# The third and fourth chunk's inverses made as one, and a new order of the opening

## The diff under test

`blk`, `inv` and `inv_tmp` become one tensor each with a dimension of two. `invert(2, 2)` makes the inverses of the third and fourth window (numbers 2 and 3) with one set of instructions, each over both halves; `inverted(n)` says at what count of the semaphore the inverse of window n is done. The other windows' inverses are made one by one as before. The order of the opening is rewritten on the DMA queue's engine, TensorE, ScalarE and VectorE: windows 2 and 3 now go step by step beside each other. ScalarE's copy to the single `uvT` also waits for the last window's read. Of the DMA queue's order, which the diff leaves out, the loads of bk and uv of the sixth window (number 5), of w3's row of blocks 10 and the second early split's pass come earlier, and the stores of the last two folds stand behind the loads of x.

```diff
@@ -129,9 +129,9 @@
         bk_row = [sb(f"bk_row{h}", [P, X, 2, D]) for h in range(2)]
         n10 = [sb(f"n10{x}", [P, X, BLK]) for x in range(4)]
         diag = sb("diag", [P, X, BLK])
-        blk = [sb(f"blk{h}", [P, BLK, BLK]) for h in range(2)]
-        inv = [sb(f"inv{h}", [P, BLK, X]) for h in range(2)]
-        inv_tmp = sb("inv_tmp", [P, BLK, X])
+        blk = sb("blk", [P, 2, BLK, BLK])
+        inv = sb("inv", [P, 2, BLK, X])
+        inv_tmp = sb("inv_tmp", [P, 2, BLK, X])
         inv_unit = sb("inv_unit", [P, BLK, X])
         invT = [sb(f"invT{h}", [P, X, BLK]) for h in range(2)]
         x_row = [sb(f"x_row{h}", [P, X, D]) for h in range(2)]
@@ -242,6 +242,10 @@
         def kept(q):
 
             return slice(DP * q, DP if q == 0 else E)
+
+        def inverted(n):
+
+            return (2 * BLK - 1) * (n + 1 if n < 2 else 3 if n < OPENING else n)
 
         def window_steps(n):
             return n + 1 < WINDOWS, n + 2 < WINDOWS
...
@@ -646,37 +650,39 @@
             for t in clears:
                 nc.gpsimd.memset(t[:], 0.0).then_inc(cleared, 1)
             pool.wait_ge(unit_turned, 1)
-            STEPS = 2 * (BLK - 1)
-
             def clear(n):
                 at = 2 * (n - OPENING)
                 pool.wait_ge(z_made, n + 1)
-                pool.wait_ge(solve, (STEPS + 1) * (n + 1))
+                pool.wait_ge(solve, inverted(n))
                 wait(pool, azk_cleared, at)
                 nc.gpsimd.memset(azk[n % 2][DP:P, :, 0, :], 0.0).then_inc(azk_cleared, 1)
                 pool.wait_ge(azk_cleared, at + 1)
                 nc.gpsimd.memset(azk[n % 2][0:DP, :, 1, :], 0.0).then_inc(azk_cleared, 1)
 
-            def invert(n):
-                at = (STEPS + 1) * n
-                x, mine = blk[n % 2], inv[n % 2]
-                wait(pool, inverse_turned, n - 1)
+            def invert(n, count=1):
+
+                at = inverted(n) - (2 * BLK - 1)
+                halves = slice(n % 2, n % 2 + count)
+                x, mine = blk[:, halves], inv[:, halves]
+                wait(pool, inverse_turned, n + count - 2)
                 wait(pool, azk_cleared, 2 * (n - OPENING))
-                nc.gpsimd.tensor_copy(mine[:], inv_unit[:]).then_inc(solve, 1)
-                pool.wait_ge(lanes_filled, n + 1)
+                nc.gpsimd.tensor_copy(mine, inv_unit[:].unsqueeze(1).broadcast_to([P, count, BLK, X])).then_inc(solve, 1)
+                pool.wait_ge(lanes_filled, n + count)
                 for j in range(BLK - 1, 0, -1):
                     lo = j // 4
-                    tmp = inv_tmp[:, 0:j, lo:X]
+                    shape = [P, count, j, X - lo]
+                    tmp = inv_tmp[:, 0:count, 0:j, lo:X]
                     pool.wait_ge(solve, at + 1)
-                    nc.gpsimd.tensor_tensor(tmp, x[:, j, 0:j].unsqueeze(2).broadcast_to([P, j, X - lo]),
-                                            mine[:, j:j + 1, lo:X].broadcast_to([P, j, X - lo]),
-                                            ALU.mult).then_inc(solve, 1)
+                    nc.gpsimd.tensor_tensor(tmp, x[:, :, j, 0:j].unsqueeze(3).broadcast_to(shape),
+                                            mine[:, :, j:j + 1, lo:X].broadcast_to(shape), ALU.mult).then_inc(solve, 1)
                     pool.wait_ge(solve, at + 2)
-                    nc.gpsimd.tensor_tensor(mine[:, 0:j, lo:X], mine[:, 0:j, lo:X], tmp, ALU.add).then_inc(solve, 1)
+                    nc.gpsimd.tensor_tensor(mine[:, :, 0:j, lo:X], mine[:, :, 0:j, lo:X], tmp, ALU.add).then_inc(solve, 1)
                     at += 2
 
-            for n in range(OPENING + 1):
-                invert(n)
+            invert(0)
+            invert(1)
+            invert(2, 2)
+            invert(OPENING)
             for n in range(OPENING, WINDOWS):
                 clear(n)
                 if n + 1 < WINDOWS:
@@ -1080,43 +1086,43 @@
             cross(4)
             turn_rows(3)
             multiply_w3(4, 3)
-            make_u0(2)
             turn_w(5)
             make_z(3)
+            multiply_w3(5, 0)
+            turn_w3(6)
+            multiply_w3(5, 1)
+            multiply_w3(5, 2)
+            make_u0(2)
+            make_u0(3)
             make_x1(2)
-            multiply_w3(5, 0)
+            make_x1(3)
             make_u1(2)
-            multiply_w3(5, 1)
+            make_u1(3)
             turn_uv(2)
-            multiply_w3(5, 2)
+            turn_uv(3)
             add_state(2)
             multiply_w3(5, 3)
             make_read(2)
-            turn_w3(6)
+            multiply_w3(6, 0)
+            add_state(3)
             make_y(2)
             turn_state(2)
-            multiply_w3(6, 0)
+            make_read(3)
             turn_rows(4)
-            multiply_w3(6, 1)
-            make_u0(3)
-            make_z(4)
-            make_x1(3)
-            multiply_w3(6, 2)
-            make_u1(3)
-            multiply_w3(6, 3)
-            turn_uv(3)
-            turn_w3(7)
-            add_state(3)
-            multiply_w3(7, 0)
-            make_read(3)
-            multiply_w3(7, 1)
             make_y(3)
             turn_state(3)
+            make_z(4)
+            turn_ar(5)
+            multiply_w3(6, 1)
+            turn_w3(7)
+            multiply_w3(6, 2)
+            turn_bk(5)
+            multiply_w3(6, 3)
+            multiply_w3(7, 0)
+            cross(5)
+            multiply_w3(7, 1)
             multiply_w3(7, 2)
-            turn_ar(5)
             multiply_w3(7, 3)
-            turn_bk(5)
-            cross(5)
             for n in range(OPENING, WINDOWS):
                 one, two = window_steps(n)
                 if OPENING < n and one:
@@ -1206,6 +1212,7 @@
 
             def copy_uvT(n):
                 act.wait_ge(turned_uv, n + 1)
+                wait(act, read_made, n)
                 nc.scalar.copy(uvT[0:E], its_both(n)[0:E].rearrange("e (x s) -> e x s", x=X)).then_inc(uvT_copied, 1)
 
             def place_state(n):
@@ -1366,28 +1373,28 @@
             copy_blocks(4)
             copy_rows(3)
             round_fold(4)
-            copy_u(2, 0, u0_made, u0_copied)
             copy_x(3)
             reset(3)
+            copy_w3(6)
+            copy_u(2, 0, u0_made, u0_copied)
+            copy_u(3, 0, u0_made, u0_copied)
             copy_u(2, 1, u1_made, u1_copied)
+            copy_u(3, 1, u1_made, u1_copied)
             copy_uvT(2)
+            round_split(1)
             place_state(2)
             round_fold(5)
-            copy_w3(6)
+            copy_uvT(3)
+            place_state(3)
             copy_state(2)
             copy_rows(4)
-            copy_u(3, 0, u0_made, u0_copied)
-            round_split(1)
+            copy_state(3)
             copy_x(4)
-            copy_u(3, 1, u1_made, u1_copied)
+            copy_r(5)
+            copy_w3(7)
             round_fold(6)
-            copy_uvT(3)
-            copy_w3(7)
-            place_state(3)
-            copy_state(3)
-            copy_r(5)
+            round_x(0)
             round_fold(7)
-            round_x(0)
             for n in range(OPENING, WINDOWS):
                 one, two = window_steps(n)
                 if OPENING < n and one:
@@ -1476,15 +1483,15 @@
                 dve.wait_ge(blocks_copied, 2 * n + 1)
                 dve.wait_ge(masked_ak, 2 * n + 1)
                 if n >= 2:
-                    dve.wait_ge(solve, (2 * BLK - 1) * (n - 1))
-                nc.vector.transpose(blk[n % 2][:], diag[:].rearrange("i x j -> i j x").unsqueeze(2).broadcast_to(
+                    dve.wait_ge(solve, inverted(n - 2))
+                nc.vector.transpose(blk[:, n % 2], diag[:].rearrange("i x j -> i j x").unsqueeze(2).broadcast_to(
                     [P, BLK, 4, X])).then_inc(lanes_filled, 1)
 
             def turn_inverse(n):
-                dve.wait_ge(solve, (2 * BLK - 1) * (n + 1))
+                dve.wait_ge(solve, inverted(n))
                 wait(dve, u1_made, n - 1)
                 nc.vector.transpose(invT[n % 2][:].rearrange("i x (y r) -> i y r x", r=4),
-                                    inv[n % 2][:].rearrange("l i y -> l y i")).then_inc(inverse_turned, 1)
+                                    inv[:, n % 2].rearrange("l i y -> l y i")).then_inc(inverse_turned, 1)
 
             def add_x1(n):
                 dve.wait_ge(x1_made, n + 1)
@@ -1672,30 +1679,30 @@
             mask_read(1)
             scale_bk(4)
             scale_y(1)
-            turn_inverse(2)
             mask_ak(4)
-            fill_lanes(4)
             scan(5)
-            add_x1(2)
             rest_of_fold(4)
             invert_decay(5, 0)
+            turn_inverse(2)
+            turn_inverse(3)
+            fill_lanes(4)
+            add_x1(2)
+            add_x1(3)
             invert_decay(5, 1)
             new_state(2)
+            rest_of_split(1)
             rest_of_fold(5)
             mask_read(2)
+            new_state(3)
             scale_y(2)
-            turn_inverse(3)
-            add_x1(3)
```

(18 more changed lines are left out.)

## The program it belongs to

```python
for t in range(S):
    y[:, :, t] = np.einsum('bhd,bhde->bhe', rt, state)
    Sa = np.einsum('bhde,bhe->bhd', state, at)
    state_decay = state * wt[:, :, None, :] - np.einsum('bhd,bhe->bhde', Sa, bt)
    state = state_decay + np.einsum('bhd,bhe->bhde', vt, kt)
...
x = y as (tokens, 320)
h = (x @ w1) * (x @ w2) @ w3
x = h @ w_out
h = np.maximum(x @ w_in, 0.0)
return h * h @ moe2_w_out
```

## Where the time went without the edit

| | before |
|---|---|
| time, median of 3 | 1058.69 us |
| the profiled execution's own time | 1060.74 us |
| its span | 1059.0 us |
| TensorE busy | 1023.2 us (97%) |
| VectorE busy | 634.7 us (60%) |
| ScalarE busy | 419.7 us (40%) |
| GpSimd busy | 486.1 us (46%) |

### One profiled run, no edit

The page is one execution under the profiler, slowest core; times in us unless marked ns, Lnnn a source line. Parts: engine busy times, 40 slices in busy tenths (PEclk is TensorE's granted clock), DMA queues, the critical chain, the costliest instruction groups (busy, mean ns, idle before and its releaser), DMA issues.

```text
span 1059.0 us, 27606 instructions
## 1 busy us (share of the span) xinstructions
PE 1023.2 (97%) x11008; PEld 880.8 (83%) x11008; DVE 634.7 (60%) x1005; ACT 419.7 (40%) x796; POOL 486.1 (46%) x1573
## 2 busy tenths in 40 slices
PE   5998989999999999999999999999999999999998
PEld 5786768779898888898888898888988888897797
DVE  6876366777875656666567566467567555442333
ACT  3453434454543343443344343334434234332332
POOL 4777755527447346346346355355365364200000
PEclk8997999999999999999999999999999999999999
DMA  9953556756886764757665757756648744555552
GB/s 177 188 127 65 155 132 170 197 165 203 226 234 178 170 150 126 180 145 180 151 157 131 176 140 202 150 134 155 160 125 217 154 117 132 154 169 184 166 170 75
DMA packets 267390, 169.05 MB, mean 160 GB/s; under 512 B 199680, under 2 KB 229376, under 8 KB 267264
## 3 DMA queue, kind: packets, MB, share of 16 engines
q1 hardware_dynamic: 267264, 167.29, 62.7%
HBM read 141.03 MB, written 26.21 MB: 158 GB/s over the span
## 4 chain that ended last, share of the span: by engine, by line
PE 79%; DVE 4%; ACT 2%; issue 1%; ACTq 0%; DVEq 0%
PE aside L866 31%; PE moe_bank L953 16%; PE moe_bank L938 8%; PE both L830 3%; PE both L730 3%; PE both L768 3%; PE both L840 2%; PE both L844 2%; PE both L760 2%; PE both L811 2%; PE both L743 1%; PE both L819 1%; PE both L793 1%; PE both L853 1%; PE both L716 1%
## 5 line engine op out<-in xcount | busy, mean ns | idle before, releaser
L671 POOL TENSOR_TENSOR inv_tmp<-blk,inv 128x60 f32<-128x60 f32 (+24 forms) x744 | 209.5, 282 | 358.4 <-DVE blk L1480 301.4
L675 POOL TENSOR_TENSOR inv<-inv,inv_tmp 128x60 f32<-128x60 f32 (+24 forms) x744 | 237.4, 319 | 58.3
L953 PE MATMUL moe_bank<-v_ring,h_hi 128*128 128x320 f32 x768 | 175.3, 315 | 0.0
L866 PE MATMUL aside<-x2T_hi,w_ring 128*128 128x512 f32 x480 | 148.0, 405 | 4.4 <-DVE h_lo L1548 4.3
L866 PE MATMUL aside<-xT_hi,w_ring 128*128 128x512 f32 x480 | 148.2, 406 | 2.2 <-DVE h_lo L1548 1.5
L1558 DVE SCALAR_TENSOR_TENSOR aside<-aside,left 128x512 f32<-128x512 f32 x96 | 66.9, 697 | 122.0 <-ACT left L1258 122.0
L953 PEld LDWEIGHTS moe_bank<-v_ring,h_hi 128*128 128x128 f32 x768 | 128.0, 188 | 3.9
L1548 DVE TENSOR_TENSOR h_lo<-aside,h_hi 128x512 fp32r<-128x512 f32 x144 | 97.4, 677 | 49.7 <-ACT h_hi L1250 49.0
L1250 ACT CAST h_hi<-aside 128x512 fp32r<-128x512 f32 x144 | 84.7, 588 | 94.9 <-DVE aside L1558 49.6
L953 PE MATMUL moe_bank<-v_ring,h_lo 128*128 128x320 f32 x384 | 118.6, 309 | 0.0
L1258 ACT ACTIVATE left<-aside 128x512 f32<-128x512 f32 x96 | 57.4, 598 | 117.3 <-PE aside L866 117.3
(11 more groups left out here) (151 smaller groups left out, 1604.2 us busy)
## 6 DMA issues: line engine op xcount, KB each, us to landing
w_ring<-gate_rows SPq DMA_DIRECT2D x40, 640.0 KB, 4.6
w_ring<-win_rows SPq DMA_DIRECT2D x40, 640.0 KB, 4.1
v_ring<-wout_rows SPq DMA_DIRECT2D x80, 320.0 KB, 3.1
v_ring<-fold_rows SPq DMA_DIRECT2D x48, 320.0 KB, 4.2
gate_rows<-w_ring SPq DMA_DIRECT2D x8, 640.0 KB, 6.4
win_rows<-w_ring SPq DMA_DIRECT2D x8, 640.0 KB, 4.4
wout_rows<-v_ring SPq DMA_DIRECT2D x16, 320.0 KB, 5.9
stage<-in_moe_w SPq DMA_DIRECT2D x8, 512.0 KB
```

What stands on the lines that cost most here:

```text
L671: nc.gpsimd.tensor_tensor(tmp, x[:, j, 0:j].unsqueeze(2).broadcast_to([P, j, X - lo]), mine[:, j:j + 1, lo:X].broadcast_to([P, j, X - lo]) ...
L675: nc.gpsimd.tensor_tensor(mine[:, 0:j, lo:X], mine[:, 0:j, lo:X], tmp, ALU.add).then_inc(solve, 1)
L866: last = nc.tensor.matmul(bank(use), w, x, start=n == 0, stop=n == len(terms) - 1)
L953: last = nc.tensor.matmul(bank(f"o{s}")[:, 0:M], h[at % RING][:, s * P:(s + 1) * P], weights[:, rest * M:(rest + 1) * M], start=f == 0 and ...
```

## Measured

The kernel needs nearly the same time, 0.48% less.

The changed kernel takes 1054.51 us (median of 11 runs) beside 1058.83 us of the kernel before (11 runs too). The ratio is 0.9952, with a 95% interval of 0.9937 to 0.9968: 5.1 us less, 3.4 to 6.7. Two of the eleven runs of the changed kernel took 1661 us (granted clock 0.56) and 4444 us (1.00), for a reason that no trace shows; ratio and interval go by the other nine, from 1051.90 to 1057.39 us with a median of 1054.33. The profiled execution has a span of 1055.6 us, where that of before had 1059.0; it is the longest of the nine, at 1057.39 us.

The account below looks back on a forecast made before the run. GpSimd's inverses were taken to bound the opening before about 146 us. Shorter wait 1.5, short idles -1.5, wait for x 1.5 and clock 2.5 sum to 4 us won, with 1054.5 us predicted, range 1049 to 1059.5.

Parts of the forecast that it names:

- The inverses bound the opening, one taking 24.5 us: Before about 146 us, GpSimd's inverses follow each other without a gap and bound the kernel, 24.5 us each.
- A second inverse adds about 6.5 us: In the pair on GpSimd, instruction time is mostly fixed, so a second inverse adds about 6.5 us instead of 24.5.
- The fifth inverse near 130 us: With the pair ending near 103 us, the fifth inverse comes near 130 us instead of 142.8.
- Fillers of 8 us shrink the wait from 4.3 to 2 or 3 us: TensorE's wait at line 768: work put ahead takes 8 us, so 4.3 us shrinks to 2 or 3.
- 1.5 us of short idles come back in the paired steps: Behind that wait, two chunks run dependent steps with hardly a filler, costing about 1.5 us of short idles.
- The output some 8 us earlier, the wait for x away: Fourth chunk's output, before at 136.30 us, comes some 8 us earlier; the wait for the experts' first x goes, 1.5 us.
- The clock gives 2.5 us: TensorE's clock, granted at 0.57 from 100 to 110 us, recovers: up to 4 us possible, 2.5 taken.
- the sum: The forecast gain in the opening: 1.5 - 1.5 + 1.5 + 2.5 = 4 us.
- the first term: The 1.5 us gained from TensorE's shorter wait at line 768.
- the last two: The 1.5 us from the wait for the experts' first x, and the 2.5 us from the clock.

## Review

### Why the prediction was right

Forecast were 1054.5 us and a faster kernel; measured were 1054.51 us and a ratio of 0.9952 (0.9937 to 0.9968). The main cause of the gain is that GpSimd makes the third and fourth inverse in 30.2 us, where one after the other they took 47.2 (69.93 to 117.15 us), so that the fourth is there at 101.1 us instead of 118.4. That brings the fourth chunk's output from 136.3 to 126.0 us and the first expert product from 145.7 to 139.8. With the new order but the two inverses made one by one the kernel took 1.0091 of the time before (TensorE stood 18.1 us ahead of the fourth chunk's u0); so the pair is worth 14.7 us within this order, give or take 3. With the pair in the old order it took 1.0079 (13.3 us ahead of the third chunk's u0). Neither half wins; together they do.

Step by step:

- *The inverses bound the opening, one taking 24.5 us.* Right, though GpSimd's own steps follow at 24.2 and 23.5 us; the fifth's turn, from which the 24.5 was read, came 1.7 us after its last sum. With single inverses and an order that took the 4.3 us wait at the third chunk's u0 away (0.3 us left), the time was 1.0008 (0.9995 to 1.0021): the wait came back as 3.4 us at the fourth chunk's u0, with the clock granted at 0.51 in the 10 us behind.
- *A second inverse adds about 6.5 us.* Right: 30.2 us for the pair, from its first product to its last sum, against 23.7 for the third alone in the kernel before (69.93 to 93.68 us). The steps of 152 elements took 442 and 507 ns, those of 76 before 313 and 347. The Trainium skill, GPSIMD Engine Reference, section 3.1 Elementwise, lists the dispatch of each instruction as a term beside the cost per element; the trace agrees that there is a fixed part, and here it is the larger one, as 8 elements took 204 ns and 76 took 313.
- *The fifth inverse near 130 us.* Right for GpSimd, which had it at 127.9 us (141.1 before); VectorE turned it at 134.2 (142.8 before).
- *Fillers of 8 us shrink the wait from 4.3 to 2 or 3 us.* Wrong. They took 6.0 us (91.67 to about 97.6), and the wait was 4.2 us in one execution of the changed kernel, 0.2 us in another, and 3.4 in one of a kernel with the same order up to there. It was also the wrong quantity to price: in the two executions TensorE came to the second chunk's y at 84.66 and 88.67 us, the pair was turned at 101.09 and 101.13 us in both, and the first expert product started at 139.81 and 138.22. Four more fillers put into the wait, in an execution as late as the second, moved that product to 139.62, and over its runs that kernel took 0.9944 (0.9924 to 0.9964), as the changed one (0.9952 and 0.9935 in two sets of runs). What sets the time there is GpSimd's end and the dependent steps behind it; a wait for it costs by the half clock that follows (38.0 us from the pair's first product to the first expert product with the long wait, 36.4 with the short).
- *1.5 us of short idles come back in the paired steps.* Right: waits of 0.61, 0.37, 0.60 and 0.62 us (the first of them just ahead of the pair), 2.2 in all, against 0.9 before, so 1.3 more.
- *The output some 8 us earlier, the wait for x away.* Right in kind, and more than forecast: 10.3 us earlier, and 9.9 in an execution that was not ahead of the kernel before when the change began to act; waits of 0.5, 1.3 and 0.7 us ahead of the experts, 2.5 in all, are gone, where 1.5 was estimated.
- *The clock gives 2.5 us.* Too much, and incomplete beyond that stretch. The same 796 matmuls up to the first expert product were busy 48.7 us instead of 51.7, but the clock was at half for 10.2 us instead of 13.7, which is worth 1.7 us at most; the rest of the 3.0 has another source, which stays open. And the half clock moved as well: behind the fifth chunk's u0, which waits 2.4 us for the sixth chunk's mask, the clock was granted at 0.50 for some 5 us, and from the first expert product to the end the changed kernel took 915.8 us instead of 913.3 (914.7 in its second trace). No term of the sum had this. With the mask made ahead of x the wait went, the clock stayed at 1.00, and the part took 910.3 us.

So the total fits better than its terms. Up to the first expert product the shorter wait gave 0.1 us where 1.5 was forecast, the short idles took 1.3, the waits ahead of the experts gave 2.5 and the busy time 3.0: 4.3 in all, where the sum had 4. What the first term missed, the last two made good. The 2.5 us given back behind it then had no counterpart in the sum. That the median came out at 1054.51 is in part luck: single executions of the changed kernel lie between 1051.9 and 1057.4 us, apart from the two that took 1661 and 4444.

The first pair of traces differs by 3.4 us, 1.6 of which was there before the change acts on TensorE, and the ratio over all runs says 3.4 to 6.7. The traced execution was the longest of its kernel's nine. The second trace of the changed kernel is 6.1 us shorter than that of before, and the kernel with the sixth chunk's mask made earlier, traced in an execution that came to the second chunk's y within 0.1 us of the trace of before, had its first expert product 5.4 us earlier. The spread between executions is thus as large as what is left to explain, and how the gain splits over the terms in a typical run stays open.

### What to carry to other kernels

Instructions whose time is mostly fixed are best joined even if the first result comes later, but only with an order made for the later arrival: here the joining alone cost 0.8%, the order alone 0.9%, and both won 0.5%. An engine's wait is worth filling only if that engine's arrival sets what follows; look for the event that stays put when the engine is early or late (here GpSimd's end, at 101.1 us in three executions with TensorE up to 4 us apart). What such a wait still costs is the half clock behind it, 1.6 us here. After such a change look also for a wait well behind it: one of 2.0 us had the clock at 1.00 behind it, and at 2.4 us a half clock. Its length isn't the whole reason, as with the pair in the old order 2.0 us had one too (0.75 over 155 to 160 us).

### What the runs showed of the hardware

TensorE's clock is granted at half for a while at different places of the same program. Over 20 to 30 us, where nothing differs in the order of TensorE's steps, the mean grant was 0.67, 0.83 and 1.00 in traces of these kernels (0.83 and 1.00 in two of the same kernel), and in the two traces where it was 1.00 it fell to 0.64 and 0.65 over 70 to 80 us instead. The level itself was one of two, 1.2 or 2.4 GHz: in the kernel before the same product of four matmuls took 2.50 us in one place and 1.24 in another:

```profile
102.26 2.50 PE L918 MATMUL moe_bank<-wo_raw,left 128*128 128x320 f32 x4
...
109.27 1.24 PE L918 MATMUL moe_bank<-wo_raw,hidden 128*128 128x320 f32 x4
```

The Trainium skill, TensorE: Matmul & The Clock Gate, section What's actually happening, says that the number of matmuls that run at the low clock varies from run to run of one kernel; these traces agree, as the half clock at 20 to 30 us was there in one trace of the changed kernel and not in the other. For readings this means that two profiles can differ by 4 us at 88 us of the span with the same code up to there, so that stretches are to be compared from a landmark on.

GpSimd's steps didn't feel TensorE's clock: from the pair's first product to its turn it was some 30 us (29.95 to 30.19) in every trace, and the turn came at the same time to 0.1 us in three executions with TensorE up to 4 us apart at the second chunk's y. What GpSimd does feel is a delay ahead of its first inverse. Where that started at 23.18 us instead of 22.08 to 22.32, the pair was turned at 102.05.
